# Masking and row maximum in one vector instruction, and scaling the weighted values instead of the probabilities

## The diff under test

The mask no longer comes from bf16 matmuls: one VectorE instruction per expert negates the scores in PSUM, adds a mask of fp32 (0 or +1e9 after the sign), writes them back and takes their minimum; the exponential then has scale -1. The probabilities are no longer scaled: the factor gate / row sum is broadcast to 64 columns per expert (VectorE), transposed by two fp32 TensorE transposes per row tile ("spread"), copied out of PSUM by ScalarE, and multiplied with the weighted values on VectorE; a copy on ScalarE ("yhi") and a subtraction on GpSimd (on VectorE for the last row tile) then split them. The transposes of the probabilities wait for the exponentials instead of the scaled probabilities, and each step's maxima stand before the scaling of the step before on VectorE.

```diff
@@ -98,18 +98,20 @@
         for m in QK_ORDER:
             plan += [("qk", (m, 0))] + late_qk.get(m, [])
         for n in range(N - 2):
-            plan += [("s", n)] + [("scale", n - 1)] * (n >= 1) + [("t", n - 2)] * (n >= 2) + [("exp", n)]
+            plan += [("s", n)] + [("scale", n - 1)] * (n >= 1) + [("t", n - 2)] * (n >= 2)
+            plan += [("spread", n // 2 - 2)] * (n >= 4 and n % 2 == 0) + [("yhi", n // 2 - 2)] * (n >= 5 and n % 2 == 1)
+            plan += [("exp", n)]
             plan += (late.get(n, []) if n == 0 else []) + BETWEEN.get(n, []) + (late.get(n, []) if n > 0 else [])
             plan += [("pv", n - 3)] * (n >= 3)
-        return plan + [("t", N - 4), ("scale", N - 3), ("s", N - 2), ("exp", N - 2), ("pv", N - 5), ("t", N - 3),
-                       ("pv", N - 4), ("scale", N - 2), ("s", N - 1), ("exp", N - 1)]
+        return plan + [("t", N - 4), ("spread", NT - 3), ("s", N - 2), ("scale", N - 3), ("exp", N - 2), ("pv", N - 5),
+                       ("t", N - 3), ("yhi", NT - 3), ("spread", NT - 2), ("pv", N - 4), ("s", N - 1), ("scale", N - 2), ("exp", N - 1)]
 
     ATTENTION = attention({}, {})
 
 
-    MLP = [("pv", N - 3), ("t", N - 2), ("h", 0), ("h", 1), ("scale", N - 1), ("t2", N - 2), ("gelu", 0), ("gelu", 1),
-           ("h", 2), ("pv", N - 2), ("t", N - 1), ("h", 3), ("t2", N - 1), ("gelu", 2), ("kv", 0), ("pv", N - 1),
-           ("gelu", 3)] + [("kv", c) for c in range(1, DC)] + [("h", 4), ("gelu", 4)]
+    MLP = [("pv", N - 3), ("t", N - 2), ("yhi", NT - 2), ("h", 0), ("h", 1), ("scale", N - 1), ("t2", N - 2), ("gelu", 0), ("gelu", 1),
+           ("h", 2), ("pv", N - 2), ("t", N - 1), ("h", 3), ("t2", N - 1), ("gelu", 2), ("spread", NT - 1), ("kv", 0), ("pv", N - 1),
+           ("yhi", NT - 1), ("gelu", 3)] + [("kv", c) for c in range(1, DC)] + [("h", 4), ("gelu", 4)]
     MIX = [("u", m) for m in range(FC)] + [("vs", 0), ("vs", 1), ("turn", 0), ("vs", 2), ("turn", 1), ("turn", 2), ("vs", 3), ("turn", 3)]
 
     MIXED = [("out_y", 0), ("out_y", 1), ("o", 0), ("out_g", 0), ("o", 1), ("out_g", 1), ("o", 2), ("x", 0),
...
-        ident_h = sb("ident_h", [P, P], BF16)
-        causal = sb("causal", [P, P], BF16)
+        causal = sb("causal", [P, SP], F32)
...
@@ -242,15 +246,19 @@
         vals = sb("vals", [P, NT, VW], F32)
         with nc.sbuf_tensor("staged_wqk", [P, DC * 2 * E * HD], F32) as staged_wqk:
             pass
+        with nc.sbuf_tensor("row_scales", [P, 2, EP, SP], F32) as row_scales:
+            pass
         yT = sb("yT", [P, 2, EP, SP], F32R)
 
-        staged = sb("staged", [P, FC * D + SP], F32)
+        staged = sb("staged", [P, NT * 512], F32)
         probs = sb("probs", [P, 2, 2, SP], F32)
         work = sb("work", [P, NT * 512], F32)
         xT = big1[:, :, 0:DC * SP].rearrange("p s (c n) -> p s c n", c=DC)
         vhat = big1[:, :, :].rearrange("p s (t n) -> p s t n", t=NT)
         x_tile = [work[:, 512 * r:512 * (r + 1)] for r in range(2)]
         sq_tile = sb("squares", [P, 512], F32)[:, :]
+        row_scale = [row_scales[:, s, :, P * (NT - 1):P * NT] for s in (LO, HI)]
+        scale_t, y_t = sq_tile[:, 0:2 * P], sq_tile[:, 2 * P:4 * P]
         pT = work[:, :].rearrange("p (r a n) -> p r a n", r=2, a=2)
         vg_tile = [staged[:, 512 * r:512 * (r + 1)] for r in range(3)]
         ln_tile = [staged[:, 1536 + 512 * r:2048 + 512 * r] for r in range(2)]
...
@@ -313,7 +319,10 @@
         qk_hi = sem("qk_hi")
         max_ready = sem("max_ready")
         row_step = sem("row_step")
-        probs_ready = sem("probs_ready")
+        row_scaled = sem("row_scaled")
+        spread_full = sem("spread_full")
+        spread_copied = sem("spread_copied")
+        yT_lo = sem("yT_lo")
         yT_hi = sem("yT_hi")
         bn_step = sem("bn_step")
         bn_waited = sem("bn_waited")
...
@@ -484,11 +493,9 @@
 
             nc.gpsimd.memset(neg_half[:, :], -0.5).then_inc(stored[0], 16)
             nc.gpsimd.memset(eps_t[:, :], 1e-6).then_inc(stored[1], 16)
-            pool.wait_ge(ident_ready, 1)
-            nc.gpsimd.tensor_copy(ident_h[:, :], ident[:, :])
             step(nc.gpsimd.memset(causal[:, :], 0.0))
 
-            nc.gpsimd.affine_select(out=causal[:, :], in_=causal[:, :], compare_op=ALU.is_ge, fill=MASKED,
+            nc.gpsimd.affine_select(out=causal[:, SP - P:SP], in_=causal[:, SP - P:SP], compare_op=ALU.is_ge, fill=MASKED,
                                     base=0, pattern=[[-1, P]], channel_multiplier=1)
             step(nc.gpsimd.memset(g_cmp[:, :, :, :].rearrange("p t e f -> p (t e f)"), 0.0))
             pool.sem_inc(consts_ready, 1)
...
@@ -526,6 +533,15 @@
                         nc.gpsimd.memset(probs[:, :, :, 0:PAD].rearrange("p r a n -> p (r a) n"), 0.0)
                         nc.gpsimd.memset(as_f32(big2[:, :, :, 0:PAD].rearrange("p s c n -> p (s c) n")),
                                          0.0).then_inc(big2_padded, 1)
+                    elif kind == "pv" and j % 2 == 1 and j < N - 1:
+
+                        t = j // 2
+                        o = PAD if t == 0 and part % 2 else 0
+                        pool.wait_ge(yT_hi, count(part, NT, t + 1))
+                        nc.gpsimd.tensor_tensor(yT[:, LO, :, P * t + o:P * (t + 1)],
+                                                y_t[:, :].rearrange("p (e n) -> p e n", e=EP)[:, :, o:P],
+                                                as_f32(yT[:, HI, :, P * t + o:P * (t + 1)]),
+                                                ALU.subtract).then_inc(yT_lo, 1)
                     elif kind == "wout":
 
                         pool.wait_ge(w_hi, PREPARED.index((kind, j)) + 1)
...
-                                                        bias=neg_max[:, j, a:a + 1], accum_out=row_sum[:, j, a:a + 1])
+                                                        bias=neg_max[:, j, a:a + 1], scale=-1.0, accum_out=row_sum[:, j, a:a + 1])
...
@@ -635,11 +651,25 @@
                                     act.wait_ge(wo_lo, 1)
                             give(nc.scalar.activation(pT[:, j % 2, a, P * lo:P * hi], x[:, 0:P * (hi - lo)],
                                                       ACT.Copy), V)
-                    elif kind == "pv" and j % 2 == 1:
+                    elif U == ("spread", NT - 1):
+
+                        x = src(U)
+                        u.wait_drained(act, part, ("y", j - 1))
+                        give(nc.scalar.activation(scale_t[:, :], x[:, 2 * P:4 * P], ACT.Copy), U)
+                    elif kind == "pv" and j % 2 == 1 and j < N - 1:
                         t = j // 2
+                        x = src(("y", t))
+                        if t > 0:
+                            u.wait_drained(act, part, ("y", t - 1))
+                        elif part > 0:
+                            u.wait_drained(act, part - 1, ("y", NT - 1))
+                        nc.scalar.activation(scale_t[:, :], x[:, 2 * P:4 * P], ACT.Copy).then_inc(spread_copied, 1)
+                    elif kind == "yhi":
+                        t = j
                         o = PAD if t == 0 and part % 2 else 0
+                        u.wait_drained(act, part, ("y", t))
                         nc.scalar.activation(yT[:, HI, :, P * t + o:P * (t + 1)],
-                                             src(("y", t))[:, 0:2 * P].rearrange("p (e n) -> p e n", e=EP)[:, :, o:P],
+                                             y_t[:, :].rearrange("p (e n) -> p e n", e=EP)[:, :, o:P],
                                              ACT.Copy).then_inc(yT_hi, 1)
                     elif kind == "gelu":
                         x = src(("h", j))
...
@@ -736,30 +766,29 @@
                 def maximum(n, a):
                     V, slot, o, K = scores_at(n, a)
                     u.wait_full(dve, part, V)
-                    nc.vector.tensor_reduce(neg_max[:, n, a:a + 1], ps[slot][:, o:o + K], AX_X, ALU.max,
-                                            negate=True).then_inc(max_ready, 1)
-
-                def scale_probs(n, maxima_of=None):
+                    x = ps[slot][:, o:o + K]
+                    nc.vector.tensor_tensor_reduce(x, x, causal[:, SP - K:SP], -1.0, -MASKED, ALU.add, ALU.min,
+                                                   neg_max[:, n, a:a + 1]).then_inc(max_ready, 1)
+
+                def scale_probs(n):
 
                     t, e = n // 2, n % 2
                     for g, (lo, hi) in enumerate(GATES):
                         if t == lo and e == 0:
                             gate_weights(g, lo, hi)
-                    if maxima_of:
-                        maximum(maxima_of, 0)
                     for V, _ in score_slots(n):
                         u.wait_drained(dve, part, V)
-                    nc.vector.tensor_scalar(row_eps[:, n, :], row_sum[:, n, :], 1e-9, None, ALU.add).then_inc(row_step, 1)
-                    if maxima_of:
-                        maximum(maxima_of, 1)
```

(92 more changed lines are left out.)

## The program it belongs to

```python
def _moe_ref(x, w_gate, wq, wk, wv, wo):            # x (8, 576, 512), 4 experts, head width 64
    w = np.exp(sel)                                  # sel: the 2 largest of x @ w_gate, less their maximum
    w /= w.sum(-1, keepdims=True) + 1e-09
    for e in range(E):
        q, k, v = x @ wq[e], x @ wk[e], x @ wv[e]
        scores = scale * (q @ k.transpose(0, 2, 1))
        causal = np.triu(np.ones((S, S), dtype=bool), 1)
        scores = np.where(causal, -1000000000.0, scores)
        scores = scores - scores.max(-1, keepdims=True)
        a = np.exp(scores)
        a /= a.sum(-1, keepdims=True) + 1e-09
        ye = a @ v @ wo[e]
        for kk in range(K):
            mask = topk[:, :, kk] == e
            out += mask[..., None] * w[:, :, kk:kk + 1] * ye
    return out
# then: h = gelu(x @ w_in); u, v = halves of h; out = x + (u * (w_sg @ layernorm(v) + b_sg)) @ w_out
```

## Where the time went without the edit

| | |
|---|---|
| time, median of 3 runs | 885.29 us (882.73 to 887.86) |
| profiled execution | 883.76 us, span 882.0 us |
| mean granted TensorE clock | 0.996 |
| PE busy | 849.6 us (96%) |
| DVE busy | 484.8 us (55%) |
| ACT busy | 392.0 us (44%) |
| POOL busy | 166.6 us (19%) |
| chain that ended last | PE 75%, DVE 12%, ACT 8% |

### Profiler output for the unedited kernel

The page is one execution under the profiler, slowest core; times in us unless marked ns, Lnnn a source line. Parts: engine busy times, 40 slices in busy tenths (PEclk is TensorE's granted clock), DMA queues, the critical chain, the costliest instruction groups (busy, mean ns, idle before and its releaser), DMA issues.

```text
span 882.0 us, 17155 instructions
## 1 busy us (share of the span) xinstructions
PE 849.6 (96%) x6797; PEld 736.9 (84%) x6797; DVE 484.8 (55%) x1257; ACT 392.0 (44%) x939; POOL 166.6 (19%) x205
## 2 busy tenths in 40 slices
PE   6798999999999999999999999999999999999898
PEld 3596798978989798987989789897998879897796
DVE  1558745476444755477443775447644575537740
ACT  0447533465234732465234652347423563246521
POOL 0402134002330033201330022400232002410220
PEclk9989999999999999999999999999999999999999
DMA  9910335003050032300331012500304000100001
GB/s 275 233 21 4 106 108 108 14 1 108 2 113 2 1 109 50 71 1 1 109 70 45 2 31 78 120 1 1 108 13 103 1 1 2 43 25 2 1 1 60
DMA packets 117407, 47.31 MB, mean 54 GB/s; under 512 B 94352, under 2 KB 110736, under 8 KB 117328
## 3 DMA queue, kind: packets, MB, share of 16 engines
q1 hardware_dynamic: 117328, 46.21, 21.0%
HBM read 35.19 MB, written 9.44 MB: 51 GB/s over the span
## 4 chain that ended last, share of the span: by engine, by line
PE 75%; DVE 12%; ACT 8%; SPq 2%; issue 1%; DMA 1%; POOL 0%; ACTq 0%; DVEq 0%
PE w L943 35%; PE t L943 20%; ACT probs L621 5%; PE t L997 4%; PE w L982 3%; PE t L1092 3%; DVE neg_max L739 3%; PE t L1013 3%; DVE probs L760 2%; PE t L1078 2%; PE w L1146 2%; PE t L1100 2%; ACT work L636 1%; DVE yT L871 1%; DVE big L788 1%
## 5 line engine op out<-in xcount | busy, mean ns | idle before, releaser
L943 PE MATMUL t<-big,wqk_s 128*128 128x288 f32 x768 | 112.4, 303 | 2.4 <-DVE big L840 1.7
L943 PE MATMUL w<-wout_s,big 128*128 128x512 f32 x432 | 108.1, 399 | 1.5 <-DVE big L788 0.5
L943 PEld LDWEIGHTS t<-big,wqk_s 128*128 128x128 f32 x768 | 105.4, 192 | 3.4 <-issue 2.3
L943 PE MATMUL w<-wsgT_s,big 128*128 128x288 f32 x768 | 107.7, 296 | 0.0
L943 PEld LDWEIGHTS w<-wsgT_s,big 128*128 128x128 f32 x768 | 104.3, 189 | 0.0
L621 ACT ACTIVATE probs<-w,neg_max 128x64 f32<-128x64 f32 (+4 forms) x160 | 83.0, 526 | 45.4 <-DVE neg_max L739 44.8
L943 PEld LDWEIGHTS w<-wout_s,big 128*128 128x128 f32 x432 | 79.6, 188 | 20.3 <-DVE big L788 3.2
L537 POOL TENSOR_TENSOR var_eps<-bn,eps_t 128x1 f32<-128x1 f32 x40 | 13.1, 328 | 413.3 <-DVE bn L776 412.6
L636 ACT ACTIVATE work<-t 128x384 f32<-128x384 f32 (+3 forms) x160 | 63.1, 450 | 44.8 <-PE t L997 42.7
L997 PE MATMUL t<-ident,probs 128*128 128x128 f32 x480 | 72.5, 282 | 7.1 <-DVE probs L760 6.0
L739 DVE TENSOR_REDUCE neg_max<-w 128x1 f32<-128x64 f32 (+4 forms) x160 | 74.0, 484 | 4.4 <-PE w L982 3.4
(11 more groups left out here) (108 smaller groups left out, 1356.4 us busy)
## 6 DMA issues: line engine op xcount, KB each, us to landing
kin<-in_k_dram SPq DMA_DIRECT2D x8, 1024.0 KB, 6.2
vin<-in_v_dram SPq DMA_DIRECT2D x8, 1024.0 KB, 8.9
out_dram<-work SPq DMA_DIRECT2D x32, 256.0 KB, 2.1
qin<-in_q_dram SPq DMA_DIRECT2D x112, 72.0 KB, 2.4
staged_win<-in_moe_w_in_dram SPq DMA_DIRECT2D x4, 512.0 KB, 5.5
staged<-in_moe_w_sg_dram SPq DMA_DIRECT2D x4, 288.0 KB, 3.9
kin<-in_k_dram SPq DMA_DIRECT2D x8, 128.0 KB, 3.0
vin<-in_v_dram SPq DMA_DIRECT2D x8, 128.0 KB, 7.0
```

The lines of the kernel that those rows point to most:

```text
L943: last = nc.tensor.matmul(o, stationary(hs, c), mv(hm, c), start=c == of[0] and p == 0, stop=c == of[-1] and p == len(PASSES) - 1)
```

## On the chip

Faster: a run takes 1.4% less time than it did.

The changed kernel takes 871.91 us (870.25 to 872.52, median of 4 runs) against 884.85 us (882.73 to 887.86) for the kernel before, run with it: ratio 0.9855, 95% interval 0.983 to 0.9881. It is 13 us faster. The profiled execution has a span of 870.7 us, 11.3 us less than the 882.0 us of before, at a mean granted clock of 0.992 (0.996 before), so the clock gave nothing.

What follows compares the result with a forecast made beforehand. The prediction took the kernel to be bound by TensorE, busy 96% of the span. Its sum was 885.3 - 19.5 (masks) + 12 (transposes) - 4 (waits) + 4 (end of batch) = about 878 us, 80% range 869 to 888.

Steps and rivals of the forecast that it cites:

- the removed mask pair: On TensorE: 160 mask matmuls removed, about 0.21 us a pair, 80 pairs; 17 to 22 us saved, 19.5 in the sum.
- The added transposes: On TensorE: two fp32 128x128 transposes for each of 40 row tiles, 80 at 0.15 us each, 12 us added.
- 3 to 5 us back: Before the probability transposes: of 6.0 us waited for scaled probabilities, 3 to 5 us saved, 4 in the sum.
- The masking instruction is not on the path: On VectorE: the new maximum may take 818 ns, but VectorE does less per step than before; no effect on the path.
- a masking instruction at half the speed of the plain one: Rival: with longer chains it stops TensorE 0.3 us in each of 80 steps, 24 us; 895 us; slower by over 0.5%: 0.13.
- The longer way at the end of a batch: From last weighted values to fifth MLP product: 30 small matmuls cover about 1 us; 0.5 us in eight batches, 4 us added.

Runs made afterwards that it cites:

- masking half: Kernel before with only masking and minimum in one vector instruction, no mask matmuls, probabilities still scaled: 878.62 us, ratio 0.9948.
- scaled values alone: Changed kernel with mask matmuls and plain maximum back, only the scaling of the weighted values kept: 886.24 us, ratio 1.0037 to the kernel before.

## Review

### Why the prediction came out as it did

The main cause: the kernel is bound by TensorE, and the change takes 8.6 us of work off it (busy 849.6 to 841.0 us). The 160 mask matmuls are worth 17 us: put back into the changed kernel as dead work they cost 16.7 us of time (18 us by the ratios to the kernel before) and 17.4 us of busy time. The 80 transposes of the row factors give back about 8 us: 8.2 us of busy time when that half was made alone. Waits give the rest, 2.7 us (both sums are of the profiled spans, which differ by 11.3 us). The new place of the scaling is needed for this: with the masks taken off TensorE alone the kernel was only 4.5 us faster. Direction and range of the forecast (878 us, 869 to 888) held; at 871.9 us the gain was 13 us and not 7. The direction came from the right cause; that the price of a mask pair was close to its mean was luck. Point by point:

**TensorE's work comes first, and the removed mask pair costs 0.21 us.** Right as to the cause and the total, by luck as to the price. The forecast had 17 to 22 us and took 19.5 us in the sum; 17 us were measured. It read 0.21 us from the start of one pair to the start of the next matmuls, which is the pair's own slot. The pair that it read stands in one of the last two steps of a batch, where it cuts a run of 64-row score matmuls in two and costs 0.41 us. In steps of 192 columns a pair costs 0.13 us, in steps of 448 columns 0.20 to 0.22 us. The mean of all 80 is 0.22 us, so too low a price for 16 pairs was offset by too high a price for others. The busy times of the groups gave too much: 22.0 us for the masks plus 4.3 us in the score matmuls are 26 us, because busy times of groups overlap where the tail of one matmul runs under the next.

**The added transposes cost 12 us, at 0.15 us each.** Mis-sized; this is the term that failed most. They cost 8 us. The 0.15 us was a group's busy time over its count, 72.5 us over 480, which holds a tail once for every short run of transposes: a run of two is 0.44 us long, of four 0.66 us, of six 0.87 us, of eight 1.09 us, so 0.11 us for each and 0.22 us once. Two more in front or behind do not add a tail. The timeline gives the price: eight probability transposes and two row-factor transposes take 1.24 us from start to the next group's start, eight alone in the kernel before 1.03 us, so a pair is 0.21 us and 40 pairs are 8.4 us. Doing all 80 twice added 7.0 us of busy time.

The rows for this, of the changed kernel and of the kernel before, in order (start us, length us):

```profile
291.24 1.09 PE L1029 MATMUL t<-ident,probs 128*128 128x128 f32 x8
292.17 0.38 PE L1059 MATMUL t<-ident,row_scales 128*128 128x128 f32 x2
292.48 1.06 PE L1013 MATMUL w<-big 64*128 64x288 f32 x12
```

```profile
295.22 1.09 PE L997 MATMUL t<-ident,probs 128*128 128x128 f32 x8
296.25 0.66 PE L982 MATMUL w<-big 64*128 64x288 f32 x6
```

**The transposes of the probabilities no longer wait; 3 to 5 us back.** Right in kind, too small, and it missed what the term is really for. The idle time before them went from 7.1 to 0.0 us. But most of the worth is not in the trace of the kernel before, since it arises only when the masks go. With the masking half made alone, TensorE had 16.3 us less to do and the kernel was only 4.5 us faster: the wait for scaled probabilities rose from 6.0 to 15.7 us. With the scaled values alone it was 3.2 us slower. The halves add up to a gain of 1.3 us, and together they bring 13 us. Taking the scaling of the probabilities out of the way between exponential and transpose is what lets the 16 us reach the end: from the masking half alone to the whole change TensorE's work grows by 7.7 us and its idle time falls by 13.9 us, from 43.6 to 29.7 us. A forecast that charges each half with the waits of the kernel before cannot see that.

**The masking instruction is not on the path.** Right as to its effect, nearly. With no mask anywhere and the plain maximum the wait for scaled probabilities was 15.1 us, with the masking instruction 15.7 us, so its length isn't what makes TensorE wait; the two kernels differ by about 2 us, which is not clear of noise. The forecast also warned of a masking instruction at half the speed of the plain one, which adds 24 us and leads to 895 us; it did not show. (Added to the forecast's own 878 us, 24 us make 902 us; 895 us follows from no sum there.) In the changed kernel's timeline (start us, length us) one step's two maxima are:

```profile
293.69 0.77 DVE L770 CUSTOM_DVE_ANT_0 w<-w,causal 128x576 f32<-128x576 f32 x1 [0.75 <-PE w L1013]
294.37 0.14 DVE L770 DVE_READ_ACCUMULATOR2_ANT neg_max<- 128x1 f32 x1
294.37 0.80 DVE L770 CUSTOM_DVE_ANT_0 w<-w,causal 128x576 f32<-128x576 f32 x1
...
295.09 0.14 DVE L770 DVE_READ_ACCUMULATOR2_ANT neg_max<- 128x1 f32 x1
```

They run from 293.69 to 295.23 us, 1.54 us, where the two plain reductions of 576 columns took 1.42 us. The Trainium skill, "VectorE: DVE Perf Modes", section "Two Vector instructions with no wait between them", says that an operation which also writes out its accumulator is two instructions; the rows show the pair, and that the short one runs beside the next long one here.

**The longer way at the end of a batch costs 0.5 us in each of eight batches, 4 us.** Too large, and built on a misreading: 60 small matmuls, not 30, stand in this gap, and they take 1.9 us rather than 1. After them the fifth MLP product waits 0.18 us. Only the last batch, which has no such matmuls, waits long, 1.9 us where it waited 1.0 us. The wait for the last yT is 3.2 us in all where it was 1.0 us, so the term is 2.2 us. Of the changed kernel, start us and length us:

```profile
310.55 1.95 PE L1127 MATMUL t<-vin,kin 128*64 128x64 f32 x60
312.68 1.66 PE L982 MATMUL t<-w_s,yT 128*128 128x512 f32 x6 [0.18 <-DVE yT L822]
```

**Left out of the forecast.** The transposes of the fourth row tile's factors wait for VectorE once in each batch, at most 0.5 us and 3.6 us in all:

```profile
PE t L1059 <- DVE row_scales L787: 3.6, 8, 0.5
```

On the other side, 1.2 us of waits before other MLP products, most of them for the exponentials, are gone.

In sum, the transposes were charged 4 us too much and the end of a batch 2 us too much, and the saved waits were 3 us too small and lacked another 1.2 us. Against that, the masks were taken to be worth 2.5 us more than they are, and a wait of 3.6 us was left out. These errors add up to the 4 us between the forecast gain of 7.5 us and the 11.3 us of the profiled spans; that they partly cancel is luck. Putting the maxima in front on VectorE made the kernel before 0.2% slower when it was done alone. What it does within the changed kernel was not tested.

### What to carry to other kernels

Price a few matmuls that are added to or taken from a busy TensorE by the time between the starts of the neighbours on both sides, with them and without them, and not by a group's busy time over its count. The slot of the matmuls alone can be wrong either way: here it was 0.22 us where a pair cost 0.13 or 0.41 us. When an engine loses work in a stage that another engine feeds with little slack, much of what was saved can come back as a wait (9.7 of 16.3 us here), so look for what must move together with it.

### What the runs showed of the hardware

Two bf16 matmuls of 128 columns on the whole array, placed inside a run of twelve score matmuls on 64 rows each, made the run longer by 0.41 us, of which 0.22 us were their own. Ahead of a run of six score matmuls of 448 columns they cost 0.20 to 0.22 us, and between full-array matmuls and a run of 192 columns 0.13 us. An fp32 transpose of 128x128 behind others of its kind added about 0.1 us, while its own row says 273 ns. The negated, masked minimum of 576 columns, with a result written back to PSUM, took 0.77 to 0.80 us with a readout of 0.14 us that overlaps the next instruction, so that two of them took 0.12 us longer than two plain reductions.
